# Fused hashed attention and mixture of experts: each tile's probabilities are transposed three steps behind its scores instead of two

### What does this kernel compute?

```python
mask = q_bucket[:, :, :, None] == k_bucket[:, :, None, :]
scores = scale * np.matmul(q, k.transpose(0, 1, 3, 2))
scores = np.where(mask, scores, -1000000000.0)
scores = scores - np.max(scores, axis=-1, keepdims=True)
attn = np.exp(scores)
attn = attn / (np.sum(attn, axis=-1, keepdims=True) + 1e-09)
attn_out = np.matmul(attn, v)
...
logits = x @ w_gate                      # x: 1536 x 512, the heads side by side
expert_idx = np.argmax(logits, axis=1)
...
h = np.maximum(np.einsum('ecd,edf->ecf', disp, w1), 0.0)     # 512 -> 1024
y = np.einsum('ecf,efd->ecd', h, w2)                         # 1024 -> 512
out[i] = gate_w[i] * y[expert_idx[i], pos[i]]
```

### What does the change do?

The transposes of tile `t` stand in step `t + 3` instead of `t + 2`, on TensorE and in the copies of both other engines; the first three steps of a pair therefore hold the last three tiles of the pair before. The value products keep their steps. Behind the last pair three tiles are left instead of two, and the slot conversions of ScalarE and VectorE (`first_slots_high`, `first_slots_low`) now stand behind the first of three copies instead of behind the first of two.

```diff
+    LAG = 3
...
 # ScalarE, pair()
-                    if t >= 2:
-                        pT1_copy(i, t - 2, warm)
+                    if t >= LAG:
+                        pT1_copy(i, t - LAG, warm)
                     elif prev:
-                        pT1_copy(i - 1, TILES - 2 + t, prev_warm)
+                        pT1_copy(i - 1, TILES - LAG + t, prev_warm)
...
 # ScalarE, behind the last pair
+            pT1_copy(PAIRS - 1, TILES - 3, True)
+            first_slots_high(0)
             pT1_copy(PAIRS - 1, TILES - 2, True)
-            first_slots_high(0)
             pT1_copy(PAIRS - 1, TILES - 1, True)
...
 # VectorE, pair()
-                    if t >= 2:
-                        pT0_copy(i, t - 2, warm)
+                    if t >= LAG:
+                        pT0_copy(i, t - LAG, warm)
                     elif prev:
-                        pT0_copy(i - 1, TILES - 2 + t, prev_warm)
+                        pT0_copy(i - 1, TILES - LAG + t, prev_warm)
...
 # VectorE, behind the last pair
+            pT0_copy(PAIRS - 1, TILES - 3, True)
+            first_slots_low(0)
             pT0_copy(PAIRS - 1, TILES - 2, True)
-            first_slots_low(0)
             pT0_copy(PAIRS - 1, TILES - 1, True)
...
 # TensorE, pair()
-                    if t >= 2:
-                        transpose_probs(i, t - 2, warm)
+                    if t >= LAG:
+                        transpose_probs(i, t - LAG, warm)
                     elif prev:
-                        transpose_probs(i - 1, TILES - 2 + t, prev_warm)
+                        transpose_probs(i - 1, TILES - LAG + t, prev_warm)
...
 # TensorE, behind the last pair
             first_slots_T(0)
+            transpose_probs(PAIRS - 1, TILES - 3, True)
             transpose_probs(PAIRS - 1, TILES - 2, True)
             transpose_probs(PAIRS - 1, TILES - 1, True)
```

### What does the profiler show before the change?

How to read it: one execution, slowest core, us unless ns; L and a number is a source line. 1 busy time by engine, 2 the same in 40 slices (tenths; PEclk the granted TensorE clock), 3 DMA queues, 4 the chain that set the end, 5 groups by cost and what they waited for, 6 DMA issues and landing times.

```text
span 466.4 us, 8576 instructions
## 1 busy us (share of the span) xinstructions
PE 447.4 (96%) x2876; PEld 347.2 (74%) x2877; DVE 333.5 (71%) x691; ACT 267.3 (57%) x556; POOL 79.0 (17%) x93
## 2 busy tenths in 40 slices
PE   5989999999999999988999998999999999999995
PEld 3565776677676777766767576898989898989894
DVE  3886777878778778788687771985858585858551
ACT  3775766567567566665588521773737373737340
POOL 7410201102002020020044451001010101010101
PEclk9999999999999999999999999999999999999999
DMA  6656497666966799719672438368484838484300
GB/s 136 138 121 155 100 190 191 153 147 214 190 153 175 162 254 299 197 59 196 209 264 66 167 150 264 118 219 304 132 310 134 302 130 314 126 310 115 145 1 32
DMA packets 58548, 82.10 MB, mean 176 GB/s; under 512 B 29350, under 2 KB 32406, under 8 KB 58520
## 3 DMA queue, kind: packets, MB, share of 16 engines
q1 hardware_dynamic: 54424, 75.03, 56.9%
q0 software_dynamic: 2240, 6.31, 3.5%
q10 hardware_dynamic: 1856, 0.40, 0.4%
HBM read 47.24 MB, written 17.08 MB: 138 GB/s over the span
## 4 chain that ended last, share of the span: by engine, by line
PE 84%; DVE 6%; SPq 3%; DMA 3%; ACT 2%; issue 1%; POOL 1%; POOLq 0%; ACTq 0%
PE score_ps L1353 17%; PE score_ps L1367 17%; PE pv_ps L1154 13%; PE score_ps L1126 13%; PE pT_ps L1139 13%; SPq L279 2%; DVE one_negmax L780 2%; PE score_ps L1283 2%; PE prep_ps L1068 2%; PE prep_ps L1171 1%; PE pT_ps L1339 1%; PE score_ps L1305 1%; PE prep_ps L1172 1%; PE prep_ps L1089 1%; SPq L283 1%
## 5 line engine op out<-in xcount | busy, mean ns | idle before, releaser
L780 DVE TENSOR_REDUCE one_negmax<-score_ps 128x1 f32<-128x768 f32 x96 | 91.3, 951 | 18.3 <-PE score_ps L1126 17.9
L550 ACT ACTIVATE probs<-score_ps,exp_coef 128x768 f32<-128x768 f32 x96 | 95.4, 994 | 4.1 <-DVE exp_coef L783 3.3
L562 ACT ACTIVATE probsT<-pT_ps 128x384 f32<-128x384 f32 x96 | 47.3, 492 | 78.1 <-PE pT_ps L1139 78.1
L1139 PEld LDWEIGHTS pT_ps<-ident,probs 128*128 128x128 f32 x576 | 64.5, 140 | 35.2 <-issue 22.7
L1139 PE MATMUL pT_ps<-ident,probs 128*128 128x128 f32 x576 | 81.4, 277 | 5.0 <-DVE probsT L793 4.6
L1154 PE MATMUL pv_ps<-probsT,v_in 128*64 128x384 f32 x384 | 72.5, 499 | 0.0
L793 DVE COPY probsT<-pT_ps 128x384 f32<-128x384 f32 x96 | 53.2, 554 | 21.4 <-PE pT_ps L1139 20.7
L1126 PE MATMUL score_ps<-hi_mask 128*128 128x384 f32 x192 | 57.6, 381 | 1.8 <-ACT probs L550 0.8
L439 POOL TENSOR_TENSOR whole<-split 128x384 f32<-128x384 f32 x28 | 28.0, 1000 | 167.7 <-DVE split L747 167.7
L686 ACT ACTIVATE w_hi<-w_raw 128x512 fp32r<-128x512 f32 x56 | 35.1, 626 | 30.9 <-PE score_ps L1367 30.1
L1126 PE MATMUL score_ps<-lo_hi 128*128 128x384 f32 x192 | 49.4, 338 | 0.0
(11 more groups left out here) (175 smaller groups left out, 696.4 us busy)
## 6 DMA issues: line engine op xcount, KB each, us to landing
w_raw<-in_moe_w SPq DMA_DIRECT2D x16, 2048.0 KB, 8.6
lo_hi<-split SPq DMA_DIRECT2D x29, 384.0 KB, 6.9
dispatch<-zero_row SPq DMA_DIRECT2D x6, 1028.0 KB, 6.2
hi_mask<-split SPq DMA_DIRECT2D x14, 384.0 KB, 6.9
slots<-dispatch SPq DMA_DIRECT2D x7, 514.0 KB, 3.8
q_in<-in_q SPq DMA_DIRECT2D x32, 96.0 KB, 3.1
v_in<-in_v SPq DMA_DIRECT2D x8, 384.0 KB, 3.5
out_moe<-zero_row SPq DMA_DIRECT2D x6, 512.0 KB, 6.4
```

What stands on the lines that cost most here:

```text
L550: act.activation(probs[:, t % NP, :].rearrange("p (a c) -> p a c", a=2), score_ps[t % 2][:, :, 0:HALF], ACT.Exp, bias=exp_coef[:, t, 1:2], ...
L562: act.activation(probsT[:, j // JH, h, JH:J, (j % JH) * P:(j % JH + 1) * P], pT_ps[1][:, 0:HALF].rearrange("p (a c) -> p a c", a=JH), ACT. ...
L780: ve.tensor_reduce(one_negmax[:, t, 1:2], score_ps[t % 2][:, :, 0:HALF], AX.XY, ALU.max, negate=True).then_inc(s.max_done, 1)
L1139: last = pe.transpose(pT_ps[bank_n][:, a * P:(a + 1) * P], probs[:, t % NP, kt * P:(kt + 1) * P], ident[:])
```

### What were the times without the change?

| | before |
|---|---|
| median of 3 runs | 466.62 us |
| the profiled execution: its time, its span | 468.3 us, 466.4 us |
| TensorE busy | 447.4 us (96%) |
| VectorE busy | 333.5 us (71%) |
| ScalarE busy | 267.3 us (57%) |
| granted TensorE clock, mean | 0.999 |
| `pT_ps` transposes (L1139) | 576, 81.4 us |
| copies out of `pT_ps0` (VectorE, L793) | 96, 554 ns each |
| copies out of `pT_ps1` (ScalarE, L562) | 96, 492 ns each |

### Faster or slower?

The kernel now needs 1.1% more time.

The changed kernel takes 471.51 us (median of 4 runs, 471.35 to 473.38), against 466.56 us before in the same comparison: 4.95 us or 1.1% slower, ratio 1.011 with a 95% interval of 1.0092 to 1.0127. The forecast was 471.5 us.

A forecast was written before the change was run, and what follows sets the result against it. TensorE's own order was taken to bound the attention. Losses of 1.3 + 1.2 + 0.6 + 2.1 = 5.2 us, less a little absorbed by later waits, gave 471.5 us, between 468.9 and 473.5 us.

The forecast's parts named there:

- The end: Behind the last pair: one more tile left, tile 10's copies behind the slot conversions, last transposes near 262.9 instead of 260.8: 2.1 us.
- the extra tile: Behind the last pair: one more tile of work, 0.8 us, said to fill waits of 0.41 and 0.26 us.
- Nothing gained in the steady pairs: Steady pairs: transposes two steps behind never wait for the exponential, so one step more buys nothing.
- pairs 1 to 5: Step 3: half 1 value products newly wait for tile 11's copy, about 0.27 us a pair, 1.3 us together.
- Pair 6: VectorE late by its routing: products start about 204.7 instead of 202.42, baring 1.4 us; 1.2 us lost after later give-back.
- Pair 7: Loss counted for pair 7 beside pair 6's: 0.6 us.
- The way in which it could have gone otherwise: VectorE runs earlier, step 3 waits vanish, the end costs only 0.8 us: 467.4 us; within 0.5% had 14%.

### Why was the prediction right, and where terms of it were off?

**The main cause.** The change slows the kernel by 4.95 us mainly because it puts VectorE's copy of a pair's last tile one step nearer to the value products that need it, while those keep their step. The copy then stands behind a row maximum of 0.95 us and its coefficient, and TensorE, which had no idle time there, stands still at step 3 of every pair from 1 to 7. With nothing changed but this one copy put ahead of the maximum, the kernel fell from 471.51 to 468.34 us (9 runs), so 3.17 us are this. A first set of 4 runs of the same kernel gave 470.25 us; its trace began pair 1 1.88 us later, and from the start of pair 1 to the last scores both traces agree (212.50 and 212.47 us, against 215.66 us changed and 212.18 us before). In the kernel before, a copy put ahead of the maximum in the same way changed nothing (466.38 against 466.55 us), so the order gains nothing by itself.

**The end.** The forecast had 2.1 us lost behind the last scores, since tile 10's copies stand behind the slot conversions and one more tile is left; the trace has 2.06 us (8.19 instead of 6.13 us from the last scores to the last value run of query half 0). One detail failed: the extra tile was to fill two waits, of 0.41 and 0.26 us. Both stayed as they were, since they are waits for the copies that free the two banks, and one more tile needs those banks too. The 2.06 us are instead, within 0.01 us, a new wait of 1.22 us for tile 10's copy and the 0.85 us of the third tile's transposes, so the size came out although the waits were not filled. Moving only the conversions behind tile 10's copies shortened this stretch from 8.19 to 7.26 us; the time of that kernel, 472.43 and 472.33 us in two sets of 4 runs, does not show the gain, since TensorE's granted clock fell in pair 6 (see the last section). With the copy of each pair's last tile already put ahead of the maximum, moving the conversions took the kernel from 468.34 to 467.42 us, 0.92 us.

**What is left.** With both alterations the kernel is still 0.87 us above the one before. Its trace has 1.12 us more behind the last scores and 0.27 us more up to them. The 1.12 us go with the extra tile: six transposes, which take 0.85 us where they stand alone, and waits for copies between its halves. No run takes this tile away while the distance stays three, so that it is the tile is read from the trace and not shown by a run.

**Nothing gained in the steady pairs.** The forecast said that the scores of tile t wait for the exponential of tile t-2 in any case, so transposes two steps behind never wait for it and a greater distance buys nothing. The traces bear this out: in the kernel before, TensorE stood 5.0 us in all ahead of these transposes, 4.6 us for VectorE's copies and 0.3 us for ScalarE's, and never measurably for an exponential. The changed kernel gained on the one before in no step except in pairs 6 and 7, where waits for a copy that were there before (0.82, 0.50 and 1.19 us in pair 6, 0.44 us in pair 7) vanished or shrank because TensorE now came later.

**The term that was off: pairs 1 to 5.** The forecast had 0.27 us of wait in each, 1.3 us together; the traces have 2.08 us. The wait was reckoned as the end of the copy less the old start of the products, with next to nothing between the copy's end and their start. The profile shows 0.13 us there (the copy ends at 140.97, the products start at 141.10), so in pairs 2 to 5 the step lost 0.37 us. The Trainium skill, Perfetto Trace Analysis, in "Per-instruction lifecycle: what the profiler-reported window actually captures", says that the spreading of a semaphore's update to the other engines is not in the reported duration; the trace agrees in having 0.13 us between the two rows, though it does not show how much of it is that. And each of pairs 2 to 5 lost 0.08 us more at step 5, a term that the forecast did not have. There the scores wait for an exponential, which stands behind a ScalarE copy that starts 0.99 us after the transposes of step 3 begin, where it started 0.91 us after them before. In the next row the weight load for the scores of step 5 of pair 2 in the changed kernel is released by ScalarE; the scores start 0.01 us behind it:

```profile
83.25 0.30 PEld L1129 LDWEIGHTS score_ps<-hi_mask 128*128 128x128 f32 x2 [0.18 <-ACT probs L551]
```

The late value products are not the reason: with the copy put ahead of the maximum they waited for nothing, and the 0.99 us and the 0.08 us stayed. Why that copy starts later is open.

**Pair 6 went the other way.** Here VectorE also routes tokens, and the forecast named 204.7 us as the products' new start, 1.4 us as bared, and 1.2 us as the net loss. The products started at 204.82 and 1.38 us were lost up to step 4, as forecast. What was too small is what later waits give back: 0.67 us and not 0.2 (a wait of 0.50 us vanished, one of 1.19 us shrank to 1.03), so the net loss was 0.71 us. Pair 7 was forecast at 0.6 us and lost 0.68.

So the terms, 5.2 us in the forecast, are 5.5 us in the traces, and they lie this near only because two were off in opposite directions, 0.8 us too little in pairs 1 to 5 and 0.5 us too much in pair 6. That the forecast of the time, 471.5 us, met the 471.51 us is luck: it took about 0.3 us off for waits that absorb something, and the medians happen to lie 0.6 us below the terms. What held is where the time is lost and why, and that it all sits on the path: from pair 1 to the last value run TensorE sets the end, so every wait bared there is paid in full unless a later wait of the same engine takes it back.

**The way in which it could have gone otherwise,** VectorE running early enough for the waits at step 3 to vanish, did not happen. In the changed kernel VectorE takes the maximum of step 2 as soon as it is through with the low part of the preparation (139.31 us in pair 4), 0.52 us ahead of the next scores on TensorE (139.83), just as before (140.09 and 140.61 us). It gained no lead, and the copy is released earlier than VectorE comes to it.

### What carries over to other kernels?

When a producer is moved later in a software pipeline, follow each consumer that keeps its place, and count the whole chain to it: the producer, the copy, and what the copying engine does first in its fixed order. A longer distance can pay only where the scheduled engine really waits for the input of the moved work; here a neighbouring instruction already waited for the same input, so it gave nothing and cost a longer drain. If the distance has to stay, put the one copy with a near consumer ahead of the other work of its engine.

### What did the runs show of the hardware that was not expected?

An idle stretch of TensorE of 2.18 us cost more in some executions than in others. In the changed kernel's trace the eight value products behind it took 1.51 us as usual, at a granted clock of 1.00. With nothing but the slot conversions moved, 50 us later in the program, both traces that were taken show the granted clock at 0.58 and 0.57 over the 3.4 us behind the same idle time, which is mostly the lower of the two levels (1.2 GHz against 2.4). The eight products took 2.33 and 2.83 us, and pair 6 lost 1.6 and 1.5 us more than in the changed kernel. The Trainium skill, TensorE: Matmul & The Clock Gate, in "Part 1: The HAM clock gate", describes these two levels and a monitor that runs freely against the start of a kernel, so that the same kernel meets it differently from run to run. The traces agree in so far as the same idle time drew a drop in one kernel and none in the other. Why it came in both traces of the one, and whether the moved conversions have any part in it is not settled by these runs. Where the copy's place was mended the idle time was 1.09 us, and the granted clock stayed at 1.00 in the traces of those kernels from 196 to 212 us.

The start of the program varies on its own: pair 1 begins between 40.4 and 42.5 us in the eight traces, and one kernel has both ends of this (42.46 and 40.58 us). In the latest starts TensorE's first twelve transposes run at half pace (six in 1.54 us instead of 0.88), though the granted clock in the profile's rows reads 1.00 there in the late and the early ones; in three traces that begin pair 1 between 40.5 and 41.1 us only some of the first six are slow (1.03 to 1.47 us). Of differences of 1 to 2 us, only what lies between two marks behind the start can be read from single traces.
